# Turning x's token blocks with VectorE transposes in place of TensorE products

## The edit

x's token blocks are turned on VectorE, by 16 transposes of 32 partitions x (3 x 32) elements a block, straight from xT to xt. The block s+1 is turned behind the two rest subtractions of block s; block 0 of the next batch is turned behind those of block 5, and its block 1 in front of the output operations. The products with the identity, the identity itself and the copy on ScalarE go. The PSUM bank that they leave becomes a second bank for theta. The stage's loop over batches on VectorE is written out.

```diff
-        TH, TOK = ps[:, 7], ps[:, 0]
+        TH = (ps[:, 7], ps[:, 0])
...
             def turn(b, s):          # ScalarE
-                turn_x(b, s)         # copy(xt[:, r], TOK[:, 0:DM])
                 turn_waves(b, s)
                 turn_highs(b, s)
...
+            def x_turn(b, s):        # VectorE
+                t, r = b * NS + s, s % 2
+                at = b * S + s * P
+                dve.wait_ge(zi_full, back(PRIME, t, 1))
+                for i in range(0, P, 32):
+                    for j in range(0, P, 32):
+                        to = xt[j:j + 32, r, :].rearrange("p (k d) -> p k d", d=P)[:, :, i:i + 32]
+                        last = nc.vector.transpose(to, xT[i:i + 32, :, at + j:at + j + 32])
+                last.then_inc(x_turned, 1)
...
             def mix(b, first, last): # VectorE
                 for s in range(1, NS):
                     if first:
                         wtok_rests(s)
                     turn(b, s)
                     z_split(b, s)
+                    if s < NS - 1:
+                        x_turn(b, s + 1)
+                    elif not last:
+                        x_turn(b + 1, 0)
...
                 if not last:
                     z_split(b + 1, 0)
+                    x_turn(b + 1, 1)
                 for i, (h, j) in enumerate(tiles):
                     dve.wait_ge(c_prod, PRIME + b * 6 + i + 1)
...
             mlp(B - 1, True)
+            x_turn(0, 0)
             turn(0, 0)
+            x_turn(0, 1)
             z_split(0, 0)
-            mix(0, True, False)
-            with dve.Fori(1, B - 1) as b:
-                mix(b, False, False)
-            mix(B - 1, False, True)
+            dve.wait_ge(o_out, PRIME + B * 6)
+            for b in range(B):
+                mix(b, b == 0, b == B - 1)
...
             def theta(b, s):         # TensorE
-                pe.wait_ge(tok_out, PRIME + t)
+                pe.wait_ge(t_frac, back(PRIME, t, 1))
                 for k in range(KX):
-                    tok = TOK[:, k * P:k * P + P]
-                    mm(tok, xs[:, LO, k, rows], identr[:], start=True, stop=False)
-                    last = mm(tok, xs[:, HI, k, rows], identr[:], start=False, stop=True)
-                last.then_inc(tok_prod, 1)
-                pe.wait_ge(t_frac, PRIME + t)
-                for k in range(KX):
-                    last = three(mm, TH[:, 0:DM], lambda a: xs[:, a, k, rows], lambda a: wth(a, k),
+                    last = three(mm, TH[s % 2][:, 0:DM], lambda a: xs[:, a, k, rows], lambda a: wth(a, k),
                                  k == 0, k == KX - 1)
                 last.then_inc(th_prod, 1)
```

More of the change, by code:

```diff
@@ L1140, in dense @@
         r1 = m.sb("ln_r1", [P, NS])
-        identf = m.sb("identf2", [P, P])
-        identr = m.sb("identr", [P, P], F32R)
         quarter = m.sb("quarter", [P, 1])
@@ L1214, in dense @@
         o_prod, o_out = m.sem("o_prod"), m.sem("o_out")
-        id_step, id_ready = m.sem("mix_id_step"), m.sem("id_ready")
-        th_prod, tok_prod, tok_out = m.sem("th_prod"), m.sem("tok_prod"), m.sem("tok_out")
+        quarter_made = m.sem("quarter_made")
+        th_prod, x_turned = m.sem("th_prod"), m.sem("x_turned")
         t_round, t_whole, t_frac, t_abs = (m.sem(n) for n in ("t_round", "t_whole", "t_frac", "t_abs"))
@@ L1247, in _ @@
             for primed in (vn_rest, g_out, g_rest, sp_prod, o_prod, v_out, uT_out, g_bias, o_out,
-                           c_prod, zi_full, z_used, z_rest, c_out, tok_out, t_frac, *stored):
+                           c_prod, zi_full, z_used, z_rest, c_out, x_turned, t_frac, *stored):
                 sp.sem_inc(primed, PRIME)
@@ L1297, in _ @@
             pool.wait_ge(att.x_out, NU)
[L1298 to L1302, removed]
+            nc.gpsimd.memset(quarter[:], float(np.float32(np.pi / 2))).then_inc(quarter_made, 1)
             for i in range(3):
@@ L1313, in _ @@
                     t, r = b * NS + s, s % 2
-                    pool.wait_ge(tok_out, PRIME + t + 1)
+                    pool.wait_ge(x_turned, PRIME + t + 1)
                     pool.wait_ge(t_cos, t + 1)
@@ L1325, in x_split @@
             def x_split(b, sem, n):
-                settle(act, id_step, 3)
+                settle(act, quarter_made, 1)
                 act.wait_ge(sem, n)
@@ L1350, in wch_highs @@
                 copy(wch[:, HI], wch_raw[:, LO]).then_inc(ch_high, 1)
[L1352 to L1356, removed]
             def turn_waves(b, s):
@@ L1393, in mlp @@
                         wsp_highs(s - 2)
-                if first:
-                    act.wait_ge(id_step, 3)
-                    copy(identr[:], identf[:]).then_inc(id_ready, 1)
                 for i, (d, h) in enumerate(halves):
@@ L1421, in mlp @@
                 for i, (j, h) in enumerate(outs):
-                    if last and i == KX:
-                        turn_x(0, 0)
                     if last and i == KX + 1:
                         turn_waves(0, 0)
-                    settle(act, id_step, 3)
+                    settle(act, quarter_made, 1)
                     act.wait_ge(o_prod, PRIME + b * 6 + i + 1)
@@ L1495, in mlp @@
                         nc.vector.bn_aggr(mv[:, s - 1], stats[:, s - 1]).then_inc(small, 1)
-                settle(dve, id_step, 3)
+                settle(dve, quarter_made, 1)
                 dve.wait_ge(v_stat, b * NS + NS)
@@ L1537, in mlp @@
                         wtok_rests(0)
+            def x_turn(b, s):
[7 more added lines that the diff above has]
+                last.then_inc(x_turned, 1)
             def turn(b, s):
-                t, r = b * NS + s, s % 2
+                t, r, th = b * NS + s, s % 2, TH[s % 2][:, 0:DM]
                 dve.wait_ge(z_rest, back(PRIME, 2 * t, 2))
                 dve.wait_ge(th_prod, t + 1)
-                ts(ta[:, r], TH[:, 0:DM], TURN, MAGIC, ALU.mult, ALU.add).then_inc(t_round, 1)
+                ts(ta[:, r], th, TURN, MAGIC, ALU.mult, ALU.add).then_inc(t_round, 1)
                 dve.wait_ge(t_round, t + 1)
@@ L1547, in turn @@
                 dve.wait_ge(t_whole, t + 1)
-                stt(out=tf[:, r], in0=TH[:, 0:DM], scalar=TURN, in1=ta[:, r], op0=ALU.mult, op1=ALU.subtract)\
+                stt(out=tf[:, r], in0=th, scalar=TURN, in1=ta[:, r], op0=ALU.mult, op1=ALU.subtract)\
                     .then_inc(t_frac, 1)
@@ L1625, in theta @@
                 if s == 0:
-                    pe.wait_ge(id_ready, 1)
                     pe.wait_ge(x_rest, (b + B) * KX)
-                pe.wait_ge(tok_out, PRIME + t)
+                pe.wait_ge(t_frac, back(PRIME, t, 1))
                 for k in range(KX):
-                    tok = TOK[:, k * P:k * P + P]
-                    mm(tok, xs[:, LO, k, rows], identr[:], start=True, stop=False)
-                    last = mm(tok, xs[:, HI, k, rows], identr[:], start=False, stop=True)
-                last.then_inc(tok_prod, 1)
-                pe.wait_ge(t_frac, PRIME + t)
-                for k in range(KX):
-                    last = three(mm, TH[:, 0:DM], lambda a: xs[:, a, k, rows], lambda a: wth(a, k),
+                    last = three(mm, TH[s % 2][:, 0:DM], lambda a: xs[:, a, k, rows], lambda a: wth(a, k),
                                  k == 0, k == KX - 1)
```

## What the kernel has to compute

```python
def _moe2_ref(x, w_theta, w_tok_r, w_tok_i, w_ch):
    theta = x @ w_theta
    cos_t, sin_t = (np.cos(theta), np.sin(theta))
    zr = x * cos_t
    zi = x * sin_t
    yr = np.einsum('ts,bsd->btd', w_tok_r, zr)
    yi = np.einsum('ts,bsd->btd', w_tok_i, zi)
    y = yr + yi
    u = x + y
    return (u + np.maximum(u @ w_ch, 0.0)).astype(np.float32)
```

## Where the time went without the edit

| what | value |
|---|---|
| median of 3 runs | 866.55 us (866.36 to 869.33) |
| the profiled execution's own time | 864.72 us |
| its span | 863.0 us |
| TensorE busy, share of the span | 803.3 us, 93% |
| VectorE busy | 573.1 us, 66% |
| ScalarE busy | 458.8 us, 53% |
| GpSimd busy | 330.7 us, 38% |
| mean granted clock of TensorE | 0.992 |

### Profiler output for the unedited kernel

How to read it: one execution, slowest core, us unless ns; L and a number is a source line. 1 busy time by engine, 2 the same in 40 slices (tenths; PEclk the granted TensorE clock), 3 DMA queues, 4 the chain that set the end, 5 groups by cost and what they waited for, 6 DMA issues and landing times.

```text
span 863.0 us, 28592 instructions
## 1 busy us (share of the span) xinstructions
PE 803.3 (93%) x12288; PEld 744.7 (86%) x12288; DVE 573.1 (66%) x1068; ACT 458.8 (53%) x881; POOL 330.7 (38%) x390
## 2 busy tenths in 40 slices
PE   2588999999999998899999999999999999999998
PEld 1467788878778786689999999999999999999997
DVE  5678999999999998658256256266356646537444
ACT  6758888888888786454243242252444324234221
POOL 8868788898787853051000000000121221222120
PEclk9979999999999999999999999999999999999999
DMA  8113121111211101110000000010500100100101
GB/s 296 57 54 115 55 57 52 56 48 57 59 44 56 35 22 56 79 57 1 1 1 1 0 0 0 1 48 17 211 1 1 55 1 1 55 0 0 55 1 55
DMA packets 21668, 38.04 MB, mean 44 GB/s; under 512 B 1841, under 2 KB 15665, under 8 KB 21553
## 3 DMA queue, kind: packets, MB, share of 16 engines
q1 hardware_dynamic: 21552, 36.35, 13.0%
HBM read 31.56 MB, written 4.72 MB: 42 GB/s over the span
## 4 chain that ended last, share of the span: by engine, by line
PE 61%; DVE 21%; ACT 7%; issue 7%; POOL 2%; DMA 1%; DVEq 0%; ACTq 0%; POOLq 0%
PE dense_ps L1114 17%; PE dense_ps L1116 17%; PE dense_ps L1115 17%; DVE w_more L697 6%; DVE t L701 5%; DVE state_pair L742 3%; ACT t L481 1%; DVE state L733 1%; DVE yf L746 1%; DVE ul_pair L726 1%; ACT ul_pair L481 1%; PE extra_ps L916 1%; PE front_ps L854 1%; PE z_ps L895 1%; PE z_ps L898 1%
## 5 line engine op out<-in xcount | busy, mean ns | idle before, releaser
L1316 POOL TENSOR_TENSOR vn_f<-vn_f 128x384 f32<-128x384 f32 x24 | 24.5, 1021 | 393.6 <-ACT vn_f L1361 393.6
L1114 PE MATMUL dense_ps<-w_spatial_pair,vn_pair 128*128 128x384 f32 x336 | 112.2, 334 | 0.0
L1115 PE MATMUL dense_ps<-w_spatial_pair,vn_pair 128*128 128x384 f32 x336 | 112.2, 334 | 0.0
L1116 PE MATMUL dense_ps<-w_spatial_pair,vn_pair 128*128 128x384 f32 x336 | 112.2, 334 | 0.0
L697 DVE TENSOR_TENSOR w_more<-t_ps,ident_band_lower 64x256 f16<-64x256 f32 x192 | 79.9, 416 | 3.2 <-PE t_ps L877 0.6
L1557 DVE TENSOR_TENSOR vn_pair<-vn_f,vn_pair 128x384 fp32r<-128x384 f32 x48 | 31.5, 658 | 58.8 <-ACT vn_pair L1323 58.8
L701 DVE STREAM_TRANSPOSE t<-z 128x512 f16<-128x512 f16 x96 | 64.9, 694 | 4.9 <-ACT z L481 4.9
L1114 PEld LDWEIGHTS dense_ps<-w_spatial_pair,vn_pair 128*128 128x128 f32 x336 | 63.1, 188 | 0.0
L1115 PEld LDWEIGHTS dense_ps<-w_spatial_pair,vn_pair 128*128 128x128 f32 x336 | 63.1, 188 | 0.0
L1116 PEld LDWEIGHTS dense_ps<-w_spatial_pair,vn_pair 128*128 128x128 f32 x336 | 63.1, 188 | 0.0
L481 ACT ACTIVATE z<-z_ps 128x256 f16<-128x256 f32 x120 | 44.8, 381 | 28.5 <-PE z_ps L898 28.0
(11 more groups left out here) (229 smaller groups left out, 2567.8 us busy)
## 6 DMA issues: line engine op xcount, KB each, us to landing
qT_in<-in_q SPq DMA_DIRECT2D x24, 256.0 KB, 2.7
k_in<-in_k SPq DMA_DIRECT2D x24, 192.0 KB, 2.4
v_in<-in_v SPq DMA_DIRECT2D x24, 192.0 KB, 2.4
outT<-g_f SPq DMA_DIRECT2D x6, 576.0 KB, 3.1
w_spatial_f<-in_w_spT SPq DMA_DIRECT2D x3, 768.0 KB, 6.1
w_in_f<-in_k SPq DMA_DIRECT2D x3, 576.0 KB, 7.4
x_f<-in_k SPq DMA_DIRECT2D x3, 576.0 KB, 9.5
w_in_f<-in_w_in SPq DMA_DIRECT2D x1, 1536.0 KB, 8.4
```

The source lines that it names most:

```text
L1114: mm(out, lhs(LO), rhs(HI), start=first, stop=False)
L1115: mm(out, lhs(HI), rhs(LO), start=False, stop=False)
L1116: return mm(out, lhs(HI), rhs(HI), start=False, stop=last)
```

## On the chip

Change in run time: +6.4%.

The changed kernel takes 923.74 us (median of 4 runs, 920.03 to 924.27) against 866.45 us before: a ratio of 1.064, 95% interval 1.061 to 1.068. Its profiled execution took 920.03 us with a span of 918.3 us, 55.3 us longer than the span before.

What follows compares the result with a forecast made beforehand. The prediction took VectorE's in-order chain to bound the changed blocks: 0.2 us more for the 12 later blocks, 7 us in the first batch and 5 us at boundaries, summed to 15 us slower, perhaps somewhat more; 884 us, range 872 to 905.

Steps and rivals of the forecast that it cites:

- The three places named: Where the mixing stage would lose time: 12 blocks of batches 1 to 3, four first-batch blocks, three batch boundaries; 15 us together.
- four blocks of the first batch: First batch on VectorE: a weight subtraction already fills the idle time, only 0.82 us free; 1.8 us lost each, 7 us.
- twelve later blocks: Batches 1 to 3: 6.06 + 2.65 = 8.7 us a block, VectorE-bound, against a period of 8.54 us; 0.2 us more.
- three batch boundaries: One turning before the x split, another before the output operations that TensorE's next sums await; about 1.7 us each, 5 us.
- a 96-element transpose: VectorE's turning of x: estimated at about 0.165 us a transpose, so 16 of them take 2.65 us a block.
- the 1.7 us forecast: Loss at each of three batch boundaries from two turnings on VectorE, about 1.7 us each, 5 us in all.
- The rate of 1.05 ns an element: VectorE operations: about 0.06 us and 1.05 ns an element, from distances of 768- and 384-element operations.
- The strongest way to the other side: Transposes 0.10 us apart, 1.6 us a block, fit VectorE's idle time; kernel takes 861 us; chance of faster 0.07.

## Review

### Why the prediction was right in direction and too low

**The main cause.** The turning of a block on VectorE takes 4.50 us, and VectorE works strictly in order. A block there begins with operations on theta, the product that TensorE makes for it; then come a wait for ScalarE and GpSimd and the two rest subtractions, which take off the high parts of their results. That took 6.06 us, with 2.48 us idle until the next theta was there; the transposes stand behind it, fill the idle time and add 2 us more. The kernel went from 866.45 to 923.74 us. With the 16 transposes replaced by one over 128 partitions at the same place (0.57 us, which leaves the 32 x 32 squares on their partitions) and all else of the change kept, it took 856.03 us. That isolates the 16 transposes as the whole loss.

**What was right.** The forecast said slower, because a block on VectorE would become longer than one on TensorE. So it was: the first theta operation of a block had waited 2.48 us for TensorE and hardly waits any more, and TensorE, which had waited 1.7 us in the whole stage, now waits 47.9 us for VectorE: 34.6 for the rest subtractions, 11.7 for the output operations and 1.6 for others. The three places named were the places: four blocks of the first batch, where the splitting of the token weights left only 0.82 us free, lost 14.4 us, twelve later blocks 24.7 us, three batch boundaries 17.1 us.

**The step that failed.** The forecast put a 96-element transpose at about 0.165 us, from the distance at which operations of 384 and 768 elements follow each other, and 16 at 2.65 us. They come 0.282 us apart and take 4.50 us. With about 4.53 us a turning, gaps included, the same sum gives 6.06 + 4.53 - 8.54 = 2.05 us for each of 12 blocks, whose period had been 8.54 us; 4.53 - 0.82 = 3.7 us for each of four blocks of the first batch, where 0.82 us were free; and 5.5 us for each of three boundaries, the 1.7 us forecast and 1.88 us more for each of two turnings. (The forecast showed no working for the 1.7 us; two turnings of 2.65 us less the 3.63 us for which VectorE stood idle at a boundary before, 0.68 + 1.52 + 1.43, give it.) That is 56 us, against 56.2 us measured at these places and 55.3 us between the spans. The forecast had added up 15 us, with the remark that small transposes might stream worse, and put the time 18 us above the kernel before. So the mechanism and the terms were right and one size was not.

**Why that size was off.** The operations that gave the distance all lay on 128 partitions, each starting where the one before had started. There the next begins about 0.085 us before the last has ended (0.55 us for one of 384 elements, 0.47 us apart). Each new transpose writes another group of 32 partitions than its predecessor, and nothing overlaps: 0.27 us for one, 0.28 us apart. With the same 16 transposes written to the partitions that they read, in runs of four on one group, a turning takes 3.04 us, and the kernel took 888.78 us, close to the 884 us forecast. It is the change of group from one operation to the next. It is not the transposing, since element-wise operations of that shape which change the group are 0.26 us apart too; and it is not the move to other partitions, since four transposes of 384 elements that stay on theirs, each on another group, are 0.58 us apart with 0.57 us for one. The rate of 1.05 ns an element was right (0.27 us for a transpose of 96 elements, 0.57 us for one of 384); the existing transpose of 512 elements, 694 ns, could confirm the rate but not the distance.

The Trainium skill has this rule on its page "VectorE: DVE Perf Modes", section "Two Vector instructions with no wait between them": an instruction that starts on another group of 32 partitions than its predecessor, in what it reads or writes, begins only when all before it have finished. The traces here agree for the group that is written, with 4.50 against 3.04 us.

**The strongest way to the other side,** in which transposes 0.10 us apart fit the idle time and the kernel takes 861 us, failed at the same point. With the one transpose of 0.57 us a block the kernel does get there, at 856.03 us, with 7.80 us a block in place of 8.54: the gain from the products that leave TensorE exists, but the 16 transposes cost far more than it.

**What was not the cause.** TensorE's granted clock fell from 0.992 to 0.968 on average, and its busy time rose by 8 us with 144 matmuls fewer. That looks like a cause, but it goes with TensorE's waits and does not set the time: with theta computed twice, 216 matmuls more, the waits for the rest subtractions and the output operations shrank from 46.3 to 24.6 us, the granted clock rose to 0.978, and the kernel took 925.35 us.

**The order matters as much as the amount.** With the same transposes moved ahead of the rest subtractions, into the 2.4 us in which VectorE waits for GpSimd and ScalarE, the kernel took 881.93 us and the later blocks 7.80 us. What it still loses against the kernel before lies in the first batch (9.2 us a block in place of 8.5) and at the boundaries, where 4.5 us of transposes stand in front of the output operations that TensorE waits for, and its clock falls behind that wait. Whether moving those too would bring the kernel below the one before was not tried.

### What to carry to other kernels

Where work is moved to an engine that works in order, add it to that engine's chain from its first operation of a block to its last, waits for others included, and compare with the period; the idle share says little. Take the cost of many small operations from rows with the same partitions in the same succession: a distance between operations that start on one group of partitions does not hold for those that change it. If such operations are needed, put them where the engine waits for others anyway, and not in front of what the limiting engine waits for.

### What the runs showed of the hardware

- 32-partition operations of 96 elements that write another group of 32 partitions than their predecessor start 0.28 us (transposes) or 0.26 us (element-wise) apart; 128-partition transposes of 96 elements start 0.17 us apart. Four transposes of 32 x 384, each staying on its own partitions but on another group than the one before, start 0.58 us apart with 0.57 us for one.
- With the transposes moved ahead of the rest subtractions, TensorE waited 3.95 us for the output operations at the first boundary and came back with matmuls 0.32 us apart in place of 0.17; the granted clock over the next 4.4 us was 0.62, then 1.00 again. The block behind such a wait took 9.8 to 10.6 us in place of 7.8, so 2 to 3 us more at each boundary. In the changed kernel VectorE's chain mostly hides this: the blocks behind its three boundaries took 10.4, 11.2 and 10.4 us, and the others 10.5 us.
